# Causal attention rebuilt in pairs of heads with keys on the partitions, ahead of a routed expert layer and a feed-forward layer

### What does this kernel compute?

```python
# q, k, v: (4, 8, 576, 64), float32; gated attention with a memory
scores = q @ k.T / 8, causal mask, minus the row's maximum
a = exp(scores); a /= a.sum(-1) + 1e-9
local = a @ v
q_p = where(q > 0, q, exp(q) - 1) + 1
mem_out = (q_p @ M_prev) / (q_p @ z_prev + 1e-6)
x = sigmoid(beta) * mem_out + (1 - sigmoid(beta)) * local      # (2304, 512)
# top-1 of 8 experts
logits = x @ w_gate; e = argmax(logits); g = softmax(logits)[e]
y = g * relu(x @ w1[e]) @ w2[e]                                # 512 -> 1024 -> 512
# feed-forward
h = y @ w_in; h = where(h > 0, h, exp(min(h, 0)) - 1)
out = h @ w_out                                                # 512 -> 2048 -> 512
```

### What was edited?

Two heads are worked on together: their queries and keys lie on partitions 0 to 63 and 64 to 127, and their matmuls alternate between the two halves. The scores are made twice. The first time only the high parts are multiplied, with queries on the partitions, to get a row maximum (kept in bf16). The second time the exact scores are made with keys on the partitions, in three products of the parts, and the maximum is added to them by a matmul with the identity; their exponential can then be used as weights directly, without turning it over. The 64 last queries and keys have forms of their own. The values have a column of ones, which gives the sums of the softmax. ScalarE takes the exponential of 2x512 columns at a time, VectorE the maxima of both heads at once. The batches are written out instead of looped; the routing of a batch is spread over the pairs 1 to 3 of the next, and its logits are written in 12 copies, 96 columns wide. Before the first pair, TensorE executes further matmuls whose result is not used.

```diff
-        BT, BO, BM = 4, 6, 7
+        B_MAX, B_UNIT, B_OUT = 0, (2, 4), 6
...
+            def mask_rows(out, at):
+                nc.tensor.matmul(out, identb[at, at], negtri[at, at], start=False, stop=True)
+            def mask_keys(out, at, stop):
+                return nc.tensor.matmul(out, negtri[at, at], identb[at, at], start=False, stop=stop)
+            def row_scores(b, m, tiles):
+                r, at = m % 2, 0
+                for i in tiles:
+                    keys = P * (i + 1)
+                    for h in range(2):
+                        nc.tensor.matmul(ps[:, B_MAX + h, at:at + keys], qhi[half(h), r, P * i:P * i + P],
+                                         khi[half(h), r, 0:keys], start=True, stop=False)
+                    for h in range(2):
+                        mm = nc.tensor.matmul(ps[:, B_MAX + h, at + P * i:at + keys], identb[:], negtri[:],
+                                              start=False, stop=True)
+                    at += keys
+                mm.then_inc(s_done, 1)
+            def row_scores_tail(b, m):
+                r = m % 2
+                for h in range(2):
+                    nc.tensor.matmul(ps[half(h), B_MAX, :], qraw[half(h), r, MAIN:S], kraw[half(h), r, 0:MAIN],
+                                     start=True, stop=True)
+                for h in range(2):
+                    nc.tensor.matmul(ps[half(h), B_MAX + 1, 0:TAIL], qraw[half(h), r, MAIN:S],
+                                     kraw[half(h), r, MAIN:S], start=True, stop=False)
+                for h in range(2):
+                    mm = nc.tensor.matmul(ps[half(h), B_MAX + 1, 0:TAIL], identb[half(h), half(h)],
+                                          negtri[half(h), half(h)], start=False, stop=True)
+                mm.then_inc(s_done, 1)
...
+            def block(out, m, j, first, last, stop=True):
+                r, keys = m % 2, slice(P * j, P * j + P)
+                for n, (k, q) in enumerate(((khi, qhi), (klo, qhi), (khi, qlo))):
+                    for h in range(2):
+                        nc.tensor.matmul(out(h)[:, 0:last - first], k[half(h), r, keys], q[half(h), r, first:last],
+                                         start=n == 0, stop=False)
+                if first == P * j:
+                    for h in range(2):
+                        mask_keys(out(h)[:, 0:P], slice(0, P), False)
+                if first == MAIN:
+                    for h in range(2):
+                        mm = nc.tensor.matmul(out(h)[:, 0:TAIL], negmax[half(h), r, QT - 1, 0:1].to_broadcast([HD, P]),
+                                              identb[half(h), half(h)], start=False, stop=True)
+                    return mm
+                for i in range(first // P, last // P):
+                    for h in range(2):
+                        at = P * i - first
+                        mm = nc.tensor.matmul(out(h)[:, at:at + P], negmax[:, r, i, h:h + 1].to_broadcast([P, P]),
+                                              identb[:], start=False, stop=P * i + P == last)
+                return mm
+            def unit(b, m, u, prev):
+                pair = b * PB + m
+                banks = unit_banks(m, u)
+                def columns(lo, hi):
+                    return lambda h: banks[:, h, lo:hi]
+                if u == 0:
+                    pe.wait_ge(k_lo, pair + 1)
+                    pe.wait_ge(q_lo, pair + 1)
+                    pe.wait_ge(max_done, pair * STEPS + STEPS)
+                    if m or prev:
+                        pe.wait_ge(p_done, pair * UNITS - 1)
+                    mm = block(columns(0, BANK), m, 0, 0, MAIN)
+                elif u == 1:
+                    if m or prev:
+                        pe.wait_ge(p_done, pair * UNITS)
+                    block(columns(0, MAIN - P), m, 1, P, MAIN)
+                    mm = block(columns(MAIN - P, BANK), m, 3, 3 * P, MAIN)
+                else:
+                    pe.wait_ge(p_done, pair * UNITS + 1)
+                    mm = block(columns(0, 2 * P), m, 2, 2 * P, MAIN)
+                    for j in range(QT - 1):
+                        mm = block(columns(2 * P + TAIL * j, 2 * P + TAIL * j + TAIL), m, j, MAIN, S)
+                mm.then_inc(u_done, 1)
...
+            def unit_tail(b, m, prev):
+                r = m % 2
+                if m or prev:
+                    pe.wait_ge(fin_done, (b * PB + m) * 2 - 1)
+                for h in range(2):
+                    nc.tensor.matmul(ps[half(h), B_OUT, FREE:FREE + TAIL], kraw[half(h), r, MAIN:S],
+                                     qraw[half(h), r, MAIN:S], start=True, stop=False)
+                for h in range(2):
+                    mask_keys(ps[half(h), B_OUT, FREE:FREE + TAIL], half(h), False)
+                for h in range(2):
+                    mm = nc.tensor.matmul(ps[half(h), B_OUT, FREE:FREE + TAIL],
+                                          negmax[half(h), r, QT - 1, 0:1].to_broadcast([HD, HD]),
+                                          identb[half(h), half(h)], start=False, stop=True)
+                mm.then_inc(u_done, 1)
+            def memory(b, m):
+                pair = b * PB + m
+                pe.wait_ge(q_phi, pair + 1)
+                pe.wait_ge(ld_m[m % 2], loads(b, m) * 16)
+                pe.wait_ge(max_done, pair * STEPS + STEPS)
                 for i in range(QT):
+                    for h in range(2):
+                        mm = nc.tensor.matmul(remembered()[:, h, i, :], qphi[half(h), P * i:P * i + P],
+                                              mzbuf[half(h), m % 2, :], start=True, stop=True)
+                mm.then_inc(mem_done, 1)
...
+            def weigh(b, m, h, tiles, prev):
...
+                for i in tiles:
+                    if h == 0:
+                        pe.wait_ge(p_done, pair * UNITS + (2, 3, 4, 4, 4)[i])
                     rows = P if i < QT - 1 else TAIL
...
+                out = ps[0:rows, LG[0], LG[1] + E * i:LG[1] + E * (i + COPIES)].rearrange("p (n e) -> p n e", e=E)
                 for c in range(DC):
+                    mm = nc.tensor.matmul(out, xT[:, i, c * rows:(c + 1) * rows],
+                                          wg[:, c, :].unsqueeze(1).to_broadcast([P, COPIES, E]),
+                                          start=c == 0, stop=c == DC - 1)
...
+            def pair_of_heads(b, m, prev, more):
+                behind, older = m + 1 < PB or more, m or prev
+                last = (b if m else b - 1, (m - 1) % PB)
+                if prev and m == 1:
+                    routing_pair(b, m, last)
+                    return
+                unit(b, m, 0, prev)
+                unit_tail(b, m, prev)
+                if older:
+                    if prev and m in (2, 3):
+                        pe.wait_ge(lg_copied if m == 2 else rank_copied, b)
+                    weigh(*last, 1, (0, 1), last[1] > 0 or prev)
+                if behind:
+                    maxima(b, m + 1, 0)
+                unit(b, m, 1, prev)
+                if older:
+                    weigh(*last, 1, (2,), prev)
+                if behind:
+                    maxima(b, m + 1, 1)
+                unit(b, m, 2, prev)
+                if behind:
+                    maxima(b, m + 1, 2)
+                if older:
+                    if prev and m == 2:
+                        ranks(b - 1)
+                    weigh(*last, 1, (3, 4), prev)
+                weigh(b, m, 0, (0, 1), prev)
+                if behind:
+                    maxima(b, m + 1, 3)
+                weigh(b, m, 0, (2, 3, 4), prev)
+                if behind:
+                    memory(b, m + 1)
...
+            def routing_pair(b, m, last):
+                unit(b, m, 0, True)
+                unit_tail(b, m, True)
+                weigh(*last, 1, (0, 1), True)
+                pe.wait_ge(memx_done, b * PB + 2)
+                turn_pair(b - 1, (0, 1))
+                unit(b, m, 1, True)
+                pe.wait_ge(xt_copied, (b - 1) * QT + 2)
+                turn_pair(b - 1, (2, 3))
+                weigh(*last, 1, (2,), True)
+                pe.wait_ge(xt_copied, (b - 1) * QT + 4)
+                turn_pair(b - 1, (4,))
+                unit(b, m, 2, True)
+                pe.wait_ge(xt_copied, b * QT)
+                maxima(b, m + 1, 0)
+                for i in range(QT):
+                    logits(b - 1, i)
+                maxima(b, m + 1, 1)
+                weigh(*last, 1, (3, 4), True)
+                maxima(b, m + 1, 2)
+                weigh(b, m, 0, (0, 1, 2), True)
+                maxima(b, m + 1, 3)
+                weigh(b, m, 0, (3, 4), True)
+                memory(b, m + 1)
...
+            def fill(count):
+                for _ in range(count):
+                    nc.tensor.matmul(ps[:, B_UNIT[1] + 1, :], onesb[:], onesb[:].unsqueeze(1).to_broadcast([P, 4, P]),
+                                     start=True, stop=True)
             pe.wait_ge(made, 14)
+            pe.wait_ge(zeroed, 5)
```

(191 more changed lines are left out.)

449 lines of the change are left out of this document (133 added, 316 removed).

### What does the profiler show before the change?

The page is one execution under the profiler, slowest core; times in us unless marked ns, Lnnn a source line. Parts: engine busy times, 40 slices in busy tenths (PEclk is TensorE's granted clock), DMA queues, the critical chain, the costliest instruction groups (busy, mean ns, idle before and its releaser), DMA issues.

```text
span 1221.6 us, 20144 instructions
## 1 busy us (share of the span) xinstructions
PE 1151.1 (94%) x6124; PEld 990.5 (81%) x6125; DVE 604.5 (49%) x1282; ACT 418.4 (34%) x853; POOL 239.2 (20%) x158
## 2 busy tenths in 40 slices
PE   4998999999999997998998998889999999999998
PEld 3887887888888876777886886679998999989997
DVE  4686565547755754446227326434342443434332
ACT  3453543444354313334116215422222323222222
POOL 1221332232233323226006106330000000000000
PEclk8797766666776689999999999889999999999999
DMA  5244226123622228437117315410010000000000
GB/s 119 61 111 138 60 60 191 48 63 76 183 70 55 88 79 310 161 112 249 34 43 243 109 39 176 164 52 27 27 27 26 0 26 26 26 26 1 27 1 26
DMA packets 48203, 102.52 MB, mean 84 GB/s; under 512 B 14992, under 2 KB 19088, under 8 KB 48144
## 3 DMA queue, kind: packets, MB, share of 16 engines
q1 hardware_dynamic: 38336, 79.51, 22.0%
q10 hardware_dynamic: 6768, 12.32, 3.1%
q0 software_dynamic: 3040, 9.96, 2.7%
HBM read 81.84 MB, written 19.94 MB: 83 GB/s over the span
## 4 chain that ended last, share of the span: by engine, by line
PE 63%; issue 20%; POOL 5%; DVE 4%; DMA 3%; ACT 1%; another core or an unknown queue 1%; SPq 1%; ACTq 1%; DVEq 0%; POOLq 0%
PE ps L696 17%; PE ps L709 16%; PE ps L522 9%; POOL wparts L409 5%; PE ps L505 4%; PE ps L480 4%; PE ps L497 3%; PE ps L482 3%; PE ps L648 2%; PE ps L538 2%; DMA kraw<-kT 1%; PE ps L485 1%; PE ps L530 1%; PE ps L681 1%
## 5 line engine op out<-in xcount | busy, mean ns | idle before, releaser
L696 PE MATMUL ps<-th,wparts 128*128 128x384 f32 x768 | 198.1, 339 | 4.5 <-ACT orow L942 3.0
L709 PE MATMUL ps<-wparts,gh 128*128 128x512 f32 x576 | 179.4, 392 | 0.0
L522 PE MATMUL ps<-vbuf,probT 128*128 128x64 f32 (+1 forms) x960 | 160.4, 325 | 6.5 <-DVE xrow L1057 3.2
L522 PEld LDWEIGHTS ps<-vbuf,probT 128*128 128x128 f32 (+1 forms) x960 | 145.0, 237 | 22.7 <-issue 10.2
L696 PEld LDWEIGHTS ps<-th,wparts 128*128 128x128 f32 x768 | 142.0, 190 | 12.9 <-issue 3.9
L1019 DVE TENSOR_REDUCE negmax<-ps 128x1 f32<-128x128 f32 (+4 forms) x160 | 86.7, 543 | 127.0 <-PE ps L485 115.1
L625 PE MATMUL ps<-wparts,xh 128*128 x368 | 118.1, 402 | 13.7 <-DVE xl L1207 10.9
L696 PE MATMUL ps<-tl,wparts 128*128 128x384 f32 x384 | 130.1, 339 | 0.0
L790 ACT ACTIVATE prob<-ps,negmax 128x128 f32<-128x128 f32 (+4 forms) x160 | 91.1, 570 | 106.1 <-PE ps L505 76.6
L709 PEld LDWEIGHTS ps<-wparts,gh 128*128 128x128 f32 x576 | 106.6, 188 | 18.3
L648 PE MATMUL ps<-wparts,hh 128*128 x352 | 112.1, 400 | 8.1 <-POOL wparts L409 4.2
(11 more groups left out here) (173 smaller groups left out, 1785.8 us busy)
## 6 DMA issues: line engine op xcount, KB each, us to landing
stage<-weights SPq DMA_DIRECT2D x52, 512.0 KB, 5.1
stage_first<-weights SPq DMA_DIRECT2D x28, 512.0 KB, 4.8
qraw<-qT SPq DMA_DIRECT2D x32, 288.0 KB, 4.3
kraw<-kT SPq DMA_DIRECT2D x32, 288.0 KB, 5.0
xs<-x_sorted ACTq DMA_DIRECT2D x24, 256.0 KB, 2.7
y_slots<-yrow ACTq DMA_DIRECT2D x23, 256.0 KB, 2.1
qpair<-qT SPq DMA_DIRECT2D x32, 144.0 KB
out<-orow SPq DMA_DIRECT2D x18, 256.0 KB, 2.1
```

The costliest lines, as they stand in the source:

```text
L522: mm = nc.tensor.matmul(ps[0:rows, BO, HD * i:HD * i + HD], probT[:, k % 2, j * rows:(j + 1) * rows], vbuf[:, (n // 2) % 2, n % 2, j, :], ...
L696: mm = nc.tensor.matmul(ps[:, H_B[f % 2], 0:GN], wparts[:, at:at + P], x[:, r, c, :], start=c == 0 and x is th and part == 0, stop=c == DC ...
L709: mm = nc.tensor.matmul(ps[:, j, :], x[:, f % RING, P * j:P * j + P], wparts[:, at:at + D], start=f == 0 and x is gh and part == 0, stop=f ...
```

### How fast was the old version?

| | before |
|---|---|
| median of three runs | 1217.98 us |
| profiled execution, time / span | 1223.33 us / 1221.6 us |
| mean granted TensorE clock over the span | 0.888 |
| busy: PE / PEld / DVE / ACT / POOL | 94% / 81% / 49% / 34% / 20% |
| chain that ended last: PE / issue / POOL / DVE / DMA | 63% / 20% / 5% / 4% / 3% |

### What was predicted before the run?

TensorE was taken to bound attention: 16 pairs at about 18 us (290), routing 30 and prologue about 15 make 335 instead of 436 us, later stages unchanged. Predicted 1128 us, range 1075 to 1190.

### Did it help?

Faster: a run takes 8.1% less time than it did.

| | before | after |
|---|---|---|
| median | 1218.26 us (4 runs) | 1118.78 us (4 runs, 1118.46 to 1160.56) |
| ratio | | 0.919, 95% interval 0.911 to 0.926 |
| span of the profiled execution | 1221.6 us | 1117.1 us |
| first to last head finished | 33.9 to 435.1 us: 401.2 | 33.9 to 328.3 us: 294.4 |
| mean granted clock in that stretch | 0.716 | 0.977 |

One of the four runs after took 1160.56 us, at a mean clock of 0.937 over its span instead of 0.977; the other three lie within 0.4 us.

What follows compares the result with a forecast made beforehand.

Steps and rivals of the forecast that it cites:

- TensorE bounds attention: Attention: TensorE, not VectorE or ScalarE, sets its time; a pair of heads costs about 26 us before, routing included.
- The work of a pair: Attention, two heads at full clock: 19 us before; after, about 16 us with the halves overlapping, 21 without.
- The overlap of the halves: Attention's scores and memory: if both array halves work at once, score columns take half of 3.5 to 5.5 us.
- Scores, masks and maxima: Per pair: score columns 3.5 to 5.5 us, halved by overlap; short bf16 matmuls about 3; narrow blocks 1 to 2.
- Weighing: Per pair of heads: it stays, 60 matmuls at about 0.12 us, less for 64 weight columns, 6.2 us.
- Routing: Routing work within the stretch of attention: adds 30 us to the 290 us of 16 pairs.
- The clock, forecast 0.85: TensorE's mean clock in attention after the change: raised to 0.85, from 0.97 early and 0.64 later before.
- the sum: Attention: 16 pairs at about 18 us are 290, routing 30, prologue about 15: 335 instead of 436 us.
- wider instructions and no transposes: Attention on TensorE: these should raise the mean clock, put at 0.85; 30 transposes less save 3.3 us a pair.
- The strongest way to the other side: Attention: halves do not overlap, 21 us of work meets the low clock, 26 to 27 a pair; chance of slower 0.08.
- Waits between maxima, scores and exponentials: Attention: some of the gain expected to be lost to these waits; no size given.

### Why was the prediction right, and what in it was off?

**The outcome.** Forecast were 1128 us (1075 to 1190), measured 1118.8. The main cause of the measured gain is TensorE's clock: in the stretch of attention its mean rose from 0.716 to 0.977 of full speed, and the stretch fell from 401 to 294 us, while the work counted at full clock (clock times time) was 287.3 and 287.8 us. The rest of the kernel did not change. The product is a little kind to the kernel before, because it counts time at the lower level too low: a pair of heads in the new order takes 17.6 us at 1.00 and 31.4 us at 0.50, not 35.2. A better estimate comes from the kernel before with useless matmuls added, whose clock was 0.902 and 0.935: its products less these matmuls (35 and 70 us) are 303 and 296 us. Against 288 us the new order then saves 8 to 15 us of work, and over 90 of the 107 us are the clock's.

**TensorE bounds attention, and a lower clock makes it longer.** Right. PE was busy 48.7 to 50 of 50 us in the windows shown of both kernels, and VectorE, ScalarE and GpSimd at most 40.

**The work of a pair, forecast 16 us instead of 19.** The saving was mis-sized: forecast 3 us, measured 0.4 to 0.5. A pair before is 18.0 to 18.1 us at full clock by the starts in the timeline (19 was the mean of a window with a clock of 0.97 and some waits), and a pair after is 17.63 us. The overlap of the halves is real, and complete where it was measured: six score products of two heads in turn take 0.73 us, three of one head alone 0.72 us. "TensorE: Matmul & The Clock Gate" of the Trainium skill (Part 3, on packing small matmuls) says that matmuls in different row groups run concurrently; the trace agrees. Memory, paired in the same way, came to 1.14 us a pair against 2.6 before. The terms that were too small are two. Scores, masks and maxima were forecast at 2.8 us of columns, about 3 us of bf16 matmuls and 1 to 2 us for narrow blocks, together 6.8 to 7.8; measured were 6.1 + 2.15 = 8.2 us. Weighing was forecast at 6.2 us and took 6.8. Routing, forecast at 30 us, took about 23: three pairs of 24.1 us instead of 17.6, and the two behind each 18.5 and about 18.

**The clock, forecast 0.85, was 0.977.** Right in direction; this term carried the gain, and it made up for the mis-sized work. That the sum came out 9 us from the measured time is luck: it reckoned with some 3 us of work saved in each of 16 pairs, 48 us, where 8 to 15 came, and with a clock that rose by half of what it did. (Also, 16 us at a clock of 0.85 are 18.8 us, where the sum has 18.) The reason given, wider instructions and no transposes, is half right. Leaving out the transposes is not what raised it: with 30 more of them in each pair the new kernel kept 1.00 and took 49 us more, no more than their own time, and turning the old kernel's probabilities by ordinary matmuls made it slower by 6%, at a mean clock in attention of 0.586 instead of 0.716. The same page of the Trainium skill (Part 4, PE-mode transpose) says that the full clock does not engage for transposes. By that, taking them out of the old kernel should have raised its clock; in this case it did not, and the measurement decides. The clock went with how many columns the stream had in a given time, in runs from both sides. The kernel before with one useless matmul of 512 columns for each tile of queries got faster, 1194 instead of about 1218 us, its clock in attention 0.90 instead of 0.72. The new kernel with the very same matmuls, but the heads one after the other instead of in turn, fell to the lower level at 31 us, had a mean clock of 0.55 in attention and took 1400 to 1426 us, worse than the kernel before. What the pairing buys there is an estimated 75 us of overlap and some 210 us of clock. Neither run tells columns apart from the part of the array in use.

**The strongest way to the other side, 1230 us if the halves did not overlap.** The mechanism was named rightly, and its size was far off: with the heads put one after the other, 1423 us. The step that failed was to take the old kernel's mixture of clock levels for a thinner stream; that stream stays at the lower level nearly always, where a pair takes 39.7 us and not 26 to 27.

**What the prediction did not see.** The logits of the routing are written in 12 copies, 96 columns wide. With 8 columns eight of these matmuls take 0.96 instead of 1.03 us, but the clock fell three times in the routing pairs, once 3.2 us into a block of logits and twice 2 to 3 us ahead of one, and stayed down for 20 to 113 us each time; the kernel took 1169 to 1212 us, 50 to 93 us more. So half or more of the 99 us gained hangs on this detail too. The filling matmuls of the prologue, in contrast, have no cost or gain that the runs show, and were not tried alone. Writing the batches out gave the old kernel 0.990 (0.979 to 1.000), at most a small part.

**Waits between maxima, scores and exponentials.** Some loss to them was forecast; hardly any came. The list of PE's waits shows 1.6 us for a maximum and none for an exponential. Another 1.4 us of idling in the last pair stands just ahead of the one fall of the clock in the new kernel's attention, 17 us long.

**What stays open.** Why the old kernel gets a lower clock still when its transposes become ordinary matmuls was not found, and the number of columns does not explain it, since it is the same. Nor was the old kernel tried without its routing or with wide logits, so how much of its low clock comes from the routing is not separated. Its trace makes this the strongest rival for the old kernel's side: in the first batch, which has no routing in it, the clock held 1.00 from 57 to 101 us without a break (after three falls up to 53.5 us), and from there to the end of attention it fell 20 times. The first matmul of the routing stands at 118.9 us; two of the 20 falls, at 101.5 and 111.5 us, come ahead of it, so routing can't be the cause of all of them.

### What carries over to other kernels?

Read the granted clock of each stage beside PE's busy time before counting instructions: a stage can be 99% busy at 0.64 of full speed, and there a reordering that makes neighbours stream at once in the two halves, or wider outputs for a short block of narrow matmuls, is worth more than the instructions it saves. Multiply clock and time of a stage in both kernels: if the products agree, most of the gain is the clock's. Do not read small differences from the product, though, and compare the same work at the same level where a trace has it: here the time at the lower level was 1.78 times that at the upper one, not twice. A fall of the clock can last many times longer than the thin stretch around which it starts.

### What did the runs show of the hardware?

- The clock has memory: pairs of heads ran at 1.00 for 60 us and, after a fall, at 0.50 for 112 us, PE busy all the time (kernel after with narrow logits). With the heads apart it stayed at 0.50 from 31 to 242 us, PE busy 210.97 of 211 us.
- The same pair of heads takes 17.6 us at a clock of 1.00 and 31.4 us at 0.50, a factor of 1.78.
- Six fp32r matmuls with 64 rows of weights each, alternating between partitions 0 to 63 and 64 to 127, take the time of three (0.73 and 0.72 us).
- At a clock of 1.00, eight fp32 matmuls of 8 columns take 0.96 us in a row, eight of 96 columns 1.03 us.
- The share "issue" of the chain of waits does not follow the clock: 20% at a mean clock in attention of 0.716 (kernel before), 16% at 0.553 (heads apart), 3% at 0.977 (kernel after) and 20% at 1.00 (kernel after with more transposes).
